# Linear attention in steps of a whole batch entry, with the phases rounded by VectorE alone, ahead of two expert layers

## The diff under test

The attention runs in 24 steps of one batch entry (8 heads) and one step to finish, in place of 48 groups of 4 heads. VectorE and GpSimd operations take 8 heads at once, in buffers for two batch entries. TensorE turns q and k in two halves of 4 heads through the same two banks as before, and the key-value products of two chunks at a time (`key_values(n, 0)` and `(n, 1)`) go through one tile of 1,024 columns instead of two of 512. Step n prepares the factors of entry n+2, does q, k, scores and states of entry n, and the values and gate logits of entry n-1. Table loads of ScalarE are written out. The order of each engine's list is new. The rounding of the phases is done by VectorE in two operations, an addition and subtraction of 1.5 * 2^23 out of PSUM and a subtraction of the phase; ScalarE's operation is gone. The rows of the attention are stored by the queue of SyncE in place of ScalarE's. The diff, cut to the functions whose order or size differs; all others take the new index alone.

```diff
-        def bank(name):
-            return ctx.enter_context(nc.psum_tensor(name, [P, 512], F32))
+        def bank(name, cols=512):
+            return ctx.enter_context(nc.psum_tensor(name, [P, cols], F32))
...
+        trig = sb("trig", [P, 2, H, 2, D])
+        grow, fade, tail = (sb(n, [P, 2, H, D]) for n in ("grow", "fade", "tail"))
+        qe, ke = sb("qe", [P, 2, H, D]), sb("ke", [P, 2, H, D])
+        QT = sb("QT", [C2, 2, H * CHUNKS, 3 * HALF])
-        KV = [KV0, KV1]
+        TQ, TK, SC, Y, PH, LX = (bank(n) for n in ("TQ", "TK", "SC", "Y", "PH", "LX"))
+        KV = bank("KV", 1024)
...
+        def early(n):
+            h = n // 2 + 2
+            return h if n >= 0 and n % 2 == 0 and h < HALVES else None
+
+        def late(n):
+            h = n // 2 + 2
+            return h if n >= 0 and n % 2 == 1 and h < HALVES else None
+
...
+            def rows_out(n):
+                t, b = divmod(n, B)
+                sp.wait_ge(s["y_out"], n + 1)
+                sp.dma_start(y_dram[t * P + b * S:t * P + b * S + P, :], ysb[:, n % 2]).then_inc(y_st[n % 2], 16)
+
...
+            def faded(n):
+                t, b = divmod(n, B)
+                wait(pool, q_in[b], (t + 1) * 32)
+                wait(pool, s["e_ok"], 2 * n + 1)
+                wait(pool, s["q_nat"], n - 1)
+                nc.gpsimd.tensor_tensor(qe[:, n % 2], heads(qin, b), grow[:, n % 2], ALU.mult).then_inc(s["qe_ok"], 1)
+
...
-            def rounded(t, b):
-
-                wait(act, s["phi_sum"], t * B + (b + 1))
-                wait(act, s["phase_ok"], t * B + b)
-                phi = PH[:, 0:H * D].rearrange("p (h d) -> p h d", d=D)
-                nc.scalar.activation(whole[:], phi, ACT.Identity, bias=big[:]).then_inc(s["whole_ok"], 1)
-
...
+            def steps_out(n):
+                wait(act, s["f_ok"], n + 1)
+                wait(act, s["s_ok"], n - 3)
+                nc.scalar.activation(heads(fac, n % B), LX[0:C2, 0:H * FACTORS].rearrange("c (h r) -> c h r", r=FACTORS), ACT.Exp).then_inc(s["fac_ok"], 1)
...
+            def turned_k(n, x):
+                wait(act, s["k_turned"], 2 * n + x + 1)
+                wait(act, s["scored"], n)
+                nc.scalar.activation(KT[:, x * GW:(x + 1) * GW], TK[0:C2, :], ACT.Copy).then_inc(s["k_ev"], 1)
...
+            def y_rows(n):
+                wait(act, s["y_ok"], n + 1)
+                wait(act, y_st[n % 2], n // 2 * 16)
...
+                nc.scalar.activation(ysb[:, n % 2], Y[:, 0:DM], ACT.Copy).then_inc(s["y_out"], 1)
+
...
+            def step(n):
+                m = n + 2 if n + 2 < NT else None
+                live, done = n < NT, n - 1 if 1 <= n <= NT else None
+                first, second = early(n), late(n)
+                if live:
+                    turned_q(n, 0)
+                    turned_k(n, 0)
+                if second is not None:
+                    nc.scalar.preload_act_table(ACT.Ln)
+                    logs(second)
+                    nc.scalar.preload_act_table(ACT.Exp)
+                    seed_turn(second)
+                elif m is not None:
+                    nc.scalar.preload_act_table(ACT.Exp)
+                if m is not None:
+                    decays(m)
+                if live:
+                    turned_q(n, 1)
+                    turned_k(n, 1)
+                if first is not None:
+                    squares(first)
+                if m is not None:
+                    onward_out(m)
+                if first is not None:
+                    absolute(first)
+                if m is not None:
+                    steps_out(m)
+                    nc.scalar.preload_act_table(ACT.Sin)
+                    cos_sin(m)
+                if second is not None:
+                    angle(second)
+                if done is not None:
+                    y_rows(done)
+                    x_rows(done)
+                    logits_out(done)
+                if first is not None:
+                    nc.scalar.preload_act_table(ACT.Sqrt)
+                    magnitude(first)
+
+            nc.scalar.preload_act_table(ACT.Sqrt)
+            act.wait_ge(s["zeroed"], 3)
+            squares(0)
+            absolute(0)
+            magnitude(0)
             act.wait_ge(a_in[1], 32)
...
-            def reduced(t, b):
-
-                wait(dve, s["whole_ok"], t * B + (b + 1))
-                wait(dve, s["trig_ok"], t * (2 * B) + (2 * b + 2 - 2 * B))
-                phi = PH[:, 0:H * D].rearrange("p (h d) -> p h d", d=D)
-                nc.vector.scalar_tensor_tensor(out=heads(phase, b), in0=whole[:], scalar=ROUND, in1=phi,
-                                               op0=ALU.subtract, op1=ALU.subtract).then_inc(s["phase_ok"], 1)
-
...
+            def reduced(n):
+                wait(dve, s["phi_sum"], n + 1)
+                wait(dve, s["phase_ok"], n)
+                wait(dve, s["trig_ok"], 2 * n - 6)
+                phi = PH[:, 0:DM].rearrange("p (h d) -> p h d", d=D)
+                nc.vector.tensor_scalar(whole[:], phi, ROUND, ROUND, ALU.add, ALU.subtract).then_inc(s["whole_ok"], 1)
+                wait(dve, s["whole_ok"], n + 1)
+                nc.vector.tensor_tensor(heads(phase, n % B), whole[:], phi, ALU.subtract).then_inc(s["phase_ok"], 1)
+
...
+            def across(n):
+                b = n % B
+                wait(dve, s["q_ev"], 2 * n + 2)
+                wait(dve, s["fac_ok"], n + 1)
+                x = QT[:, n % 2].rearrange("c (h j) w -> c h j w", j=CHUNKS)
+                e = fac[:, b * H:(b + 1) * H, 0:CHUNKS].unsqueeze(3).broadcast_to([C2, H, CHUNKS, HALF])
                 nc.vector.tensor_tensor(x[:, :, :, HALF:2 * HALF], x[:, :, :, 2 * HALF:3 * HALF], e, ALU.mult).then_inc(s["q2b_ok"], 1)
 
...
+            def first_state(n):
+                wait(dve, s["s_ok"], n - 3)
+                wait(dve, s["fac_ok"], n + 1)
+                wait(dve, s["y_ok"], n - 1)
+                nc.vector.tensor_tensor(M[:, n % 2, 0], heads(state, n % B), carried(n, CHUNKS), ALU.mult).then_inc(s["m_ok"], 1)
+
+            def kept(n, j):
+                wait(dve, s["m_ok"], 4 * n + j + 1)
+                wait(dve, s["s_ok"], n)
+                nc.vector.tensor_tensor(T[:, j % 2], M[:, n % 2, j], carried(n, CHUNKS + 1 + j), ALU.mult).then_inc(s["t_ok"], 1)
+
+            def added(n, j):
+                wait(dve, s["t_ok"], 4 * n + j + 1)
+                wait(dve, s["kv_ok"], 2 * n + j // 2 + 1)
+                new = KV[0:C2, :].rearrange("c (k x) -> c k x", k=2)[:, :, 0:GH * 2 * D].rearrange("c k (h a d) -> c k h a d", a=2, d=D)[:, :, :, j % 2]
+                old = T[:, j % 2].rearrange("c (k h) d -> c k h d", k=2)
                 if j + 1 < CHUNKS:
-                    nc.vector.tensor_tensor(M[:, g % 2, j + 1], T[:, j % 2], new, ALU.add).then_inc(s["m_ok"], 1)
+                    nc.vector.tensor_tensor(M[:, n % 2, j + 1].rearrange("c (k h) d -> c k h d", k=2), old, new, ALU.add).then_inc(s["m_ok"], 1)
                 else:
-                    nc.vector.tensor_tensor(group_state(g), T[:, j % 2], new, ALU.add).then_inc(s["s_ok"], 1)
...
+            def step(n):
+                m = n + 2 if n + 2 < NT else None
+                nxt = n + 1 if n + 1 < NT else None
+                first, second = early(n), late(n)
+                first_state(n)
+                kept(n, 0)
+                if second is not None:
+                    denominator(second)
+                    cap(second)
+                added(n, 0)
+                kept(n, 1)
+                if nxt is not None:
+                    faded(nxt)
+                added(n, 1)
+                kept(n, 2)
+                across(n)
+                if m is not None:
+                    reduced(m)
+                if second is not None:
+                    log_ratio(second)
+                    exact_den(second)
+                    log_decay(second)
+                    exact_rden(second)
+                if nxt is not None:
+                    rotated(nxt)
+                added(n, 2)
+                if first is not None:
+                    square_sum(first)
+                if second is not None:
+                    tangent(second)
+                kept(n, 3)
+                masks(n)
+                added(n, 3)
+                if nxt is not None:
+                    carried_keys(nxt)
+                if first is not None:
+                    flips(first)
+                if second is not None:
+                    signed(second)
+
+            square_sum(0)
...
+            def key_values(n, a):
+                t, b = divmod(n, B)
+                wait(pe, v_in[b], (t + 1) * 80)
+                wait(pe, s["k3_nat"], n + 1)
+                if a == 0:
+                    wait(pe, s["s_ok"], n)
+                else:
+                    wait(pe, s["m_ok"], 4 * n + 3)
+                at = slice(a * 64, (a + 1) * 64)
+                for h in range(H):
...
+            def values(n):
+                p, b = n % 2, n % B
```

(116 more changed lines are left out.)

751 lines of the change are left out of this document (250 added, 501 removed).

## What the kernel has to compute

```python
# q, k, v, a_re, a_im: [B, H, S, D] = [4, 8, 768, 48], float32
mag = sqrt(a_re * a_re + a_im * a_im)
scale = minimum(mag, 0.999) / (mag + 1e-06)
a_re_n, a_im_n = a_re * scale, a_im * scale
for t in range(S):
    ar, ai = a_re_n[:, :, t, :, None], a_im_n[:, :, t, :, None]
    new_re = ar * S_re - ai * S_im
    new_im = ar * S_im + ai * S_re
    kv = einsum('bhd,bhe->bhde', k[:, :, t], v[:, :, t])
    S_re, S_im = new_re + kv, new_im
    y[:, :, t] = einsum('bhd,bhde->bhe', q[:, :, t], S_re)
x = y.transpose(0, 2, 1, 3).reshape(B * S, H * D)     # 3072 x 384
logits = x @ w_gate                                   # 384 x 8, and x @ w_output_gate
```

## Baseline

| what | before |
|---|---|
| device time, median of 3 (lowest, highest) | 1132.2 us (1126.19, 1132.36) |
| span of the profiled execution | 1129.5 us |
| TensorE (PE) busy | 1021.4 us, 90% |
| VectorE (DVE) busy | 644.2 us, 57% |
| ScalarE (ACT) busy | 563.2 us, 50% |
| GpSimd (POOL) busy | 210.8 us, 19% |

### Profiler output for the unedited kernel

How to read it: one execution, slowest core, us unless ns; L and a number is a source line. 1 busy time by engine, 2 the same in 40 slices (tenths; PEclk the granted TensorE clock), 3 DMA queues, 4 the chain that set the end, 5 groups by cost and what they waited for, 6 DMA issues and landing times. The chain is left out here.

```text
span 1129.5 us, 27384 instructions
## 1 busy us (share of the span) xinstructions
PE 1021.4 (90%) x10480; PEld 876.2 (78%) x10481; DVE 644.2 (57%) x1373; ACT 563.2 (50%) x910; POOL 210.8 (19%) x193
## 2 busy tenths in 40 slices
PE   5878877888788879889999999999899999999997
PEld 3456656665656667769999999999888888888886
DVE  5577887788779878765555656566642222121210
ACT  7568677767776776205544455444532222222221
POOL 2212131213121322123011110000012222222222
PEclk9567787777787779889999999999999999999999
DMA  9314343342434221084331312230000000000000
GB/s 186 73 33 82 75 90 70 67 99 52 89 61 83 54 58 43 24 278 170 135 121 33 133 65 105 82 112 0 1 1 29 1 28 1 28 8 22 19 10 28
DMA packets 172050, 74.86 MB, mean 66 GB/s; under 512 B 152864, under 2 KB 165280, under 8 KB 171936
## 3 DMA queue, kind: packets, MB, share of 16 engines
q1 hardware_dynamic: 165408, 59.15, 20.9%
q0 software_dynamic: 3072, 9.44, 2.5%
q10 hardware_dynamic: 3456, 4.72, 1.1%
HBM read 63.86 MB, written 9.44 MB: 65 GB/s over the span
## 5 line engine op out<-in xcount | busy, mean ns | idle before, releaser
L1201 PE MATMUL B<-xT,W 128*128 x1488 | 173.0, 277 | 2.5 <-issue 2.4
L1201 PEld LDWEIGHTS B<-xT,W 128*128 128x128 f32 x1488 | 170.7, 193 | 3.0 <-issue 3.0
L1123 DVE TENSOR_TENSOR W2l<-W,W2h 128x768 fp32r<-128x768 f32 x124 | 113.3, 955 | 36.8 <-ACT W2h L1023 36.0
L1391 PE MATMUL L<-zT,high 128*128 128x512 f32 x324 | 126.7, 391 | 2.6 <-DVE low L1347 2.6
L1391 PE MATMUL L<-zT_low,high 128*128 128x512 f32 x324 | 126.8, 392 | 0.0
L1391 PE MATMUL L<-zT,low 128*128 128x512 f32 x324 | 126.7, 391 | 0.0
L1023 ACT ACTIVATE W2h<-W 128x768 fp32r x124 | 104.6, 847 | 33.9 <-PE B L1219 31.5
L303 POOL TENSOR_TENSOR qn<-qe,trig 128x384 f32<-128x384 f32 x48 | 62.9, 1310 | 248.7 <-ACT trig L375 244.7
L1299 POOL TENSOR_TENSOR h_low<-h_full,hz 128x512 fp32r<-128x512 f32 x36 | 46.4, 1289 | 314.2 <-ACT hz L1332 314.2
L1364 DVE TENSOR_TENSOR m<-L,m 128x512 f32<-128x512 f32 x36 | 24.9, 691 | 130.2 <-PE L L1391 130.2
L1332 ACT ACTIVATE hz<-h_full 128x512 fp32r<-128x512 f32 x36 | 22.8, 632 | 149.4 <-DVE h_full L1370 149.4
(11 more groups left out here) (179 smaller groups left out, 2058.5 us busy)
## 6 DMA issues: line engine op xcount, KB each, us to landing
W<-in_moe_w SPq DMA_DIRECT2D x16, 1536.0 KB
are<-in_a_re SPq DMA_DIRECT2D x12, 384.0 KB, 3.9
aim<-in_a_im SPq DMA_DIRECT2D x12, 384.0 KB, 5.1
qin<-in_q SPq DMA_DIRECT2D x24, 192.0 KB, 3.0
kin<-in_k SPq DMA_DIRECT2D x24, 192.0 KB, 3.4
vin<-in_v SPq DMA_DIRECT2D x24, 192.0 KB, 3.2
vblk<-in_v SPq DMA_DIRECT2D x96, 48.0 KB, 2.4
attention_rows<-ysb ACTq DMA_DIRECT2D x24, 192.0 KB, 3.2
```

Of the source, the lines that this page charges most:

```text
L1123: nc.vector.tensor_tensor(W2l[:, g], w2raw[:, bass.ds(base + g * GC, GC)], W2h[:, g], ALU.subtract).then_inc(s["w2_low_ok"], 1)
L1201: ins = nc.tensor.matmul(banks[2 * p + half][:, j % 4 * P:(j % 4 + 1) * P], W1[:, w, c * FF + j * P:c * FF + (j + 1) * P], xf[:, bass.ds(x ...
L1391: ins = nc.tensor.matmul(out_, stationary(a_, c), moving(b_, c), start=(c == 0 and k == 0), stop=(c == count - 1 and k == 2))
```

## A guess before measuring

It took the attention as bound by overlapping work on TensorE, VectorE and ScalarE. Step pairs of 42.2 against 35.0 us add 72 us over ten pairs, the end steps about 4: 1208 us, range 1150 to 1250.

## Timing with the edit

Slower: a run takes 10.6% more time than it did.

The changed kernel takes 1248.42 us (median of 4; 1246.87 to 1252.13) against 1130.16 us for the kernel before (median of 4, one execution more than on the page above; 1126.19 to 1132.36): 1.106 times as long, 95% interval 1.102 to 1.109. It is 118 us slower.

The account below looks back on a forecast made before the run.

Parts of the forecast that it names:

- the main mechanism: In the attention, the new order makes TensorE wait at the gate rows for ScalarE's list; 3.9 us idle in an even step.
- The forecast of the pause: At the gate rows, TensorE idles 3.9 us with handovers behind ScalarE's list, then 0.6 more for the copy of xT.
- even step: Attention step claimed to take 18.8 us: 14.3 us of TensorE work plus idle time of 3.9 and 0.6 us.
- odd step: Attention step with more ScalarE work ahead of the second q half, claimed to take 23.4 us.
- TensorE's work in a step: In the attention, 49.19/60 of a 17.5 us batch entry, claimed as 14.3 us of work.
- a batch entry: In the attention of the kernel before, one entry was claimed to take 70/4 = 17.5 us.
- ten pairs: Pairs of even and odd attention steps, each claimed at 42.2 us against 35.0; together they add 72 us.
- the steps at the ends: Attention steps outside the ten pairs, claimed to add about 4 us.
- a gain on VectorE: In the attention, merged operations save 3 to 4 us a batch entry, less about 0.55 for the extra rounding.
- The rival of the forecast: In the attention, VectorE is the limit, saves 2 to 3 us per entry: 1085 us; faster by over 1% got 0.15.
- ScalarE's copy of the second half of q: In odd steps, it comes after about 11 us of ScalarE work, where TensorE has only 8 us of work.
- as above: In an odd step, 4.7 and 1.9 us were added with these words, within the claimed 23.4 us.

## Review

### Why the prediction was right, and where its sizes were off

The forecast was slower, 1208 us in a range of 1150 to 1250, and 1248.4 us were measured. The direction and the main mechanism were right; the loss was 118 us where 76 were forecast. The measured time lies only 2 us inside the range: TensorE's work grew by 71 us, for which the sum had no term, and it was the width of the range that covered it. That part is luck.

The main cause. In the changed kernel TensorE's list has factors, gate rows (the transposes of the attention's rows for the experts' gates), logits and the next turning of q in a row, and the gate rows wait for a copy that ScalarE makes only behind the factors, a table load of 1.28 us and three trig passes. In 21 of 24 steps TensorE stood still for 3.4 to 4.2 us there, 81.5 us in all, where the kernel before had 11.2. With the two copies of the attention's rows moved ahead of that table load, and nothing else changed, the wait was 1.8 us and the kernel took 1166.0 us in place of 1248.4: 82 us, 70% of the loss. (By the ratios to the kernel before, 1.106 and 1.037, it is 77 us.) Between the two profiled executions, 85 us apart, 51 us were idle time and 34 us TensorE's own work, which became shorter as the granted clock rose from 0.71 to 0.77.

The forecast of the pause was right. It said 3.9 us in front of the gate rows and 0.6 for the transposed copy in an even step. The trace has 3.44 and 0.58. In an odd step, in which ScalarE also makes logs and an arctangent for half a tile, it has 4.17.

The term that was mis-sized is TensorE's work in a step. It was carried over from the kernel before as 14.3 us. From one turning of q to the next an even step took 23.3 us (229.48 to 252.75) where 18.8 were forecast, and with the two waits of 3.44 and 0.58 us taken off 19.3 us remain. Odd steps took 25.5 and 24.3 us for 23.4. Over the attention (from 40 us on) TensorE was busy for 434.1 us in place of 362.8, with the same products to make. Two things make up those 71 us, and the forecast had neither:

- The order of the key-value products, which contract over 64 rows of the array. Before, neighbours in the list used rows 0 to 63 and rows 64 to 127 in turn, on two banks; after the change eight in a row use the same half, four on each bank. Their busy time rose from 55.6 to 100.1 us, 44.5 of the 71, at the same count and the same mean duration. With halves and banks in turn again (which gave heads 4 to 7 the wrong chunks, so that only the time counts) it was 56.9 us and the kernel took 1219.2 us, 29 us less. In the kernel before, the exchange of the two loops alone raised it to 87.2 us and cost 0.9%. The diff showed this order: what changed was which loop is outside. The records of the changed kernel start 85 or 160 ns apart where the bank changes as where it does not, so a change of the bank alone does not bring the overlap.
- The clock. All other products together took 26.8 us more (434.1 - 100.1 against 362.8 - 55.6), at a granted clock of 0.71 for 0.78. With four spare products in the pause at the gate rows the clock was 0.84, the work without the spares 378.9 us, and the kernel 41 us faster for more work. So these pauses of 3.4 to 4.2 us cost more than their length: behind the one that ends at 249.97 us, sixteen key-value records took 2.87 us at a granted clock of 0.50 (1.2 GHz), and later in the same step 1.59 us at 1.00. The clock is also in the 100.1 us: with the copies early and the order of the products as it was, they took 87.7.

The Trainium skill, page "TensorE: Matmul & The Clock Gate", section "Part 3: Packing small matmuls — row/col tiling", says that a weight load overlaps with matmuls in flight only when the two use different row groups. The trace agrees in direction: the weight loads of these products took 47.2 us before and 90.9 when the groups no longer alternated, at means of 198 and 205 ns. It does not show the "only": with one half in a row the records of loads and products still lie over each other (1.43 us of loads in 1.59 us of products).

The forecast also read the kernel before too fast. It took 17.5 us for a batch entry, from four rounding operations in a stretch of 70 us. Another such stretch has three (its length; VectorE busy and count; granted clock, DMA share, GB/s):

```profile
195.00:265.00 70.00, 1.65 (x3) 0.75 0.36 74
```

From the operation at 173.02 us to the twelfth after it at 397.74 an entry took 18.7 us, a pair of steps 37.5 and not 35.0, and TensorE's work by the same share 15.4 us and not 14.3. In the changed kernel a pair took 47.8 us (eight pairs, from 133.46 to 515.85) where 42.2 were forecast. So ten pairs cost 103 us, and not 72, and the steps at the ends 15, and not 4.

What the forecast took for a gain on VectorE was real and bought no time. VectorE's work in the attention fell from 351.2 to 312.1 us, and its idle time grew by more. In the kernel before, the extra rounding operation gave VectorE 10.5 us more work, and ScalarE 8.7 us less, at a ratio of 1.001. VectorE had the largest share in the stretch that the forecast read (51 of 60 us), but over the attention TensorE has more (362.8 and 351.2 of 440 us). All this speaks against VectorE as the bound; no run changed VectorE's work in the kernel before and nothing else. The rival of the forecast, 1085 us through a shorter VectorE list and waits that fit into slack, fell with the wait at the gate rows, which did not fit. The rounding had no measurable part in the outcome: with it given back to ScalarE the changed kernel took 1248.9 us.

For odd steps the forecast put ScalarE's copy of the second half of q behind table loads and logs, some 11 us, where TensorE has 8 us of work: a wait of about 3 us in each of ten steps. (The terms of an odd step add up to 23.2 us, not 23.4, and 1.9 us of them are called "as above" and not worked out; nothing hangs on it.) The wait was there, up to 3.4 us in front of the scores, but in six steps only, 17.3 us in all; in the others TensorE's longer work covered it. With the key-value products in turn it stood in all ten, 34.7 us. To move those copies to the front made the kernel 12 us slower, since the decays behind them were awaited by the next product (29.9 us).

The accounts. With the copies early and the halves in turn, 95 of the 118 us were back (1153.1 us), less than the 82 and 29 us of the two alone. With spare products in the odd steps' wait as well, 108 were (1140.5 us, 1.2% above the kernel before). Both kernels have the wrong chunks in heads 4 to 7. A kernel with both gains and all values right, with the key-value products and the states taken by 4 heads at a time, took 1170.5 us, 4.5 us more than with the early copies alone, as its order made new waits. The remainder of some 13 us was not taken apart further, and the move of the stores from ScalarE's queue to SyncE's was not tried alone. Also open is the clock: with the second copies of q and k and TensorE's values moved forward as well, the idle time was lowest, 55 us, and the clock 0.74, lower than the 0.77 with the rows' copies moved alone, in one profiled execution each.

### What to carry to other kernels

When a pipeline is coarsened, follow each engine's list through one step and look for a short copy that another engine waits for behind a table load or long passes: its place in the list cost 82 us here, while 39 us less work for VectorE bought no time. When a loop over halves and a loop over heads are exchanged, look whether neighbouring products still use different row halves, and judge that by the group's busy time, not by its mean. A pause of TensorE can cost its own length and the slower work behind it, so size both; spare products in the pause show whether it does (41 us here, nothing in the kernel before). And read the time of a loop from the starts of one operation many turns apart, not from a count in a short stretch.

### What was not expected of the hardware

- 768 key-value records took 100.1 us with the same row half in a row and 56.9 us with halves in turn, at means of 296 and 303 ns: the mean of a record did not show the overlap.
- 64 us of spare products made a kernel 41 us faster (1248.4 to 1207.0 us, clock 0.71 to 0.84); in the kernel before, 22 us of spares changed nothing (ratio 0.9985, clock 0.78 either way).
- Less idle time came with a lower clock once: 72.6 us idle at 0.77 against 55.1 us idle at 0.74, in one profiled execution each (1161.8 and 1169.3 us); both kernels have a median of 1166 us.
- In the changed kernel the key-value records start 85 ns apart at the full clock, also where the bank changes; with halves and banks in turn they start in pairs, a pair every 85 ns.
